# Top-32 masked attention with routed experts: maximum of the halves at the group's beginning, sums and differences apart on GpSimd, one-input merge

### What does this kernel compute?

```python
B, H, S, D = 4, 8, 576, 64            # attention
scores = q @ k.T / sqrt(D)            # for each batch and head, 576 x 576
kth = 32nd largest score of each row
p = exp(where(scores >= kth, scores, -1e9) - rowmax)
x = (p / (sum(p) + 1e-9)) @ v         # heads side by side: 4 x 576 tokens of 512
# experts: E = 8, F = 1024. A token takes its argmax expert, or the expert of the
# token before it where its local gate is at least 0.5
out = p_gate[e] * (relu(x @ w1[e]) @ w2[e])
```

### Which lines change?

The maximum of the halves of group g, which stood late in group g - 1, now stands at the beginning of group g, and right behind it the merge of group g - 1. The merge is a reduction by minimum with one input instead of an elementwise minimum of two; for that the list of the upper half is stored in rising order. GpSimd's sum and difference were made together, for group g + 2 in its step g; now the step makes the difference for g + 1 behind its three subtractions, and then the sum for g + 2. ScalarE's third `below` stands ahead of the first exponential.

```diff
-TOPS = TOPK + 1 + TOPK // 2
+MERGED = 1 + TOPK // 2
+TOPS = TOPK + MERGED
...
@@ ScalarE, step @@
                     ahead(k, 0)
                     below(r, GROUP * k)
                     below(r, GROUP * k + 1)
+                    below(r, GROUP * k + 2)
                     if k > 0 or not first:
                         take_oT(*before(r, k))
                     exponentiate(r, GROUP * k)
                     ahead(k, 1)
-                    below(r, GROUP * k + 2)
@@ VectorE @@
+            def top_at(g, j, low, rnd):
+
+                if low:
+                    return top[:, g % 2, j, TOPK + 1 + 8 * rnd:TOPK + 9 + 8 * rnd]
+                block = top[:, g % 2, j, TOPK - 8 - 8 * rnd:TOPK - 8 * rnd]
+                return bass.AP(block.tensor, block.offset + 7, [*block.ap[:-1], [-1, 8]])
+
             def best(g, j, low, rnd):
-                at = low * (TOPK + 1) + 8 * rnd
-                dve.max(top[:, g % 2, j, at:at + 8], half_at(g, j, low, rnd)).then_inc(chain, 1)
+                dve.max(top_at(g, j, low, rnd), half_at(g, j, low, rnd)).then_inc(chain, 1)
...
             def merge(g, j0=0, j1=GROUP, done=0):
 
-                a = top[:, g % 2, j0:j1, TOPK // 2 - 1:TOPK]
-                step, n = a.ap[-1]
-                a = bass.AP(a.tensor, a.offset + step * (n - 1), [*a.ap[:-1], [-step, n]])
+                both = top[:, g % 2, j0:j1, 0:MERGED]
+                both = bass.AP(both.tensor, both.offset, [*both.ap, [TOPK, 2]])
                 hold(dve, chain, CHAIN * g + (done or CHAIN))
-                dve.tensor_tensor(cuts[:, j0:j1, :], a, top[:, g % 2, j0:j1, TOPK:TOPS], ALU.min).then_inc(cuts_done, 1)
+                dve.tensor_reduce(cuts[:, j0:j1, :], both, AX.X, ALU.min).then_inc(cuts_done, 1)
...
             def first_best(g):
 
+                if g > 0:
+                    larger_halves(g)
+                    merge(g - 1)
                 if g > 1:
                     hold(dve, nmax_done, g - 1)
                 for j in range(GROUP):
                     hold(dve, upper_done, GROUP * g + (j + 1 if g == 0 else GROUP))
                     best(g, j, 0, 0)
                     if g > 0 and j == 0:
-                        merge(g - 1)
-                    if g > 0 and j == 1:
                         threshold(g - 1)
...
@@ largest @@
                     for j in range(GROUP):
                         strike(g, j, 0, 2)
-                    larger_halves(g + 1)
                     behind(g, 21)
@@ GpSimd @@
+            def sums(g):
+
+                a, b = (x.bitcast(I32) for x in halves_at(g))
+                hold(pool, evac, BIAS + GROUP * (g + 1))
+                pool.tensor_tensor(pair[:, 2 + g % 2, :, :].bitcast(I32), a, b, ALU.add).then_inc(summed, 1)
+
             def smaller_halves(g):
 
-                a, b = (x.bitcast(I32) for x in halves_at(g))
                 larger, smaller = (pair[:, at, :, :].bitcast(I32) for at in (0, 2 + g % 2))
-                hold(pool, evac, BIAS + GROUP * (g + 1))
-                pool.tensor_tensor(smaller, a, b, ALU.add).then_inc(summed, 1)
                 hold(pool, summed, g + 1)
                 hold(pool, upper_done, GROUP * (g + 1))
                 pool.tensor_tensor(smaller, smaller, larger, ALU.subtract).then_inc(lower_done, 1)
...
                     subtract(1)
                     if not final:
                         subtract(2)
+                        smaller_halves(GROUPS * r + k + 1)
                     early_moves(GROUPS * (r - 2) + k)
                     if GROUPS * r + k + 2 < TILES // GROUP:
-                        smaller_halves(GROUPS * r + k + 2)
+                        sums(GROUPS * r + k + 2)
...
+            sums(0)
             smaller_halves(0)
             biases(0, 0)
-            smaller_halves(1)
+            sums(1)
```

More of the change, by code:

```diff
@@ L104, in build @@
         top = sb("top", [P, 2, GROUP, TOPS])
-        cuts = sb("cuts", [P, GROUP, TOPK // 2 + 1])
+        cuts = sb("cuts", [P, GROUP, MERGED])
         kth = sb("kth", [P, 2, GROUP])
@@ L1020, in half_at @@
                 return pair[:, 2 + g % 2 if low else min(rnd, 1), j, :]
+            def top_at(g, j, low, rnd):
[3 more added lines that the diff above has]
+                return bass.AP(block.tensor, block.offset + 7, [*block.ap[:-1], [-1, 8]])
             def best(g, j, low, rnd):
-                at = low * (TOPK + 1) + 8 * rnd
-                dve.max(top[:, g % 2, j, at:at + 8], half_at(g, j, low, rnd)).then_inc(chain, 1)
+                dve.max(top_at(g, j, low, rnd), half_at(g, j, low, rnd)).then_inc(chain, 1)
             def strike(g, j, low, rnd):
-                at = low * (TOPK + 1) + 8 * rnd
-                dve.match_replace(half_at(g, j, low, rnd + 1), top[:, g % 2, j, at:at + 8], half_at(g, j, low, rnd),
+                dve.match_replace(half_at(g, j, low, rnd + 1), top_at(g, j, low, rnd), half_at(g, j, low, rnd),
                                   NEG).then_inc(chain, 1)
@@ L1463, in biases @@
                     hold(pool, p_done, BIAS + GROUP * (g - 1))
-                pool.tensor_scalar(nmax[:, k % 2, :], top[:, k % 2, :, 0], -1.0, None, ALU.mult).then_inc(nmax_done, 1)
+                pool.tensor_scalar(nmax[:, k % 2, :], top[:, k % 2, :, TOPK - 1], -1.0, None, ALU.mult).then_inc(nmax_done, 1)
             def before(r, k, d):
```

### Where does the old version spend its time?

The page is one execution under the profiler, slowest core; times in us unless marked ns, Lnnn a source line. Parts: engine busy times, 40 slices in busy tenths (PEclk is TensorE's granted clock), DMA queues, the critical chain, the costliest instruction groups (busy, mean ns, idle before and its releaser), DMA issues.

```text
span 948.6 us, 17046 instructions
## 1 busy us (share of the span) xinstructions
PE 776.3 (82%) x4434; PEld 416.6 (44%) x4435; DVE 740.5 (78%) x2393; ACT 513.2 (54%) x1074; POOL 518.1 (55%) x554
## 2 busy tenths in 40 slices
PE   3666777685799999766998997579998889999995
PEld 1344444444444444443444443444444444444442
DVE  7999999998989999989999999899988441110100
ACT  2766676664667677646776776477776401111110
POOL 3666676664767767547677766476776221011111
PEclk7777776866699999966999999679999999999998
DMA  3090101020147868801477678014779663755720
GB/s 126 14 406 25 52 2 52 15 89 15 61 179 297 321 237 310 343 15 60 187 299 312 248 316 325 15 60 192 273 294 353 234 237 108 306 220 203 317 78 24
DMA packets 23464, 171.19 MB, mean 180 GB/s; under 512 B 5259, under 2 KB 6539, under 8 KB 15184
## 3 DMA queue, kind: packets, MB, share of 16 engines
q10 hardware_dynamic: 6624, 96.47, 25.8%
q1 hardware_dynamic: 12912, 62.43, 17.6%
q0 software_dynamic: 3840, 11.28, 3.3%
HBM read 160.73 MB, written 10.75 MB: 181 GB/s over the span
## 4 chain that ended last, share of the span: by engine, by line
PE 41%; DVE 27%; issue 18%; ACT 6%; DMA 2%; POOL 2%; ACTq 1%; DVEq 0%; POOLq 0%; SPq 0%
DVE top L1024 13%; DVE pair L1028 9%; PE ps L573 7%; PE ps L726 7%; PE ps L731 7%; PE ps L582 7%; PE ps L476 4%; PE ps L447 4%; PE ps L437 2%; ACT p_sb L815 2%; ACT pT_sb L823 2%; DMA w_sb<-in_w 2%; POOL p_sb L1483 2%; DVE cuts L1047 1%; PE ps L566 1%
## 5 line engine op out<-in xcount | busy, mean ns | idle before, releaser
L1024 DVE MAX8 top<-pair 128x8 f32<-128x288 f32 x864 | 336.6, 444 | 0.6 <-DVE own L1272 0.3
L1028 DVE MATCH_REPLACE8 pair<-top,pair 128x288 f32<-128x288 f32 x576 | 248.5, 443 | 0.3 <-issue 0.2
L447 PE MATMUL ps<-id_sb,p_sb 128*128 128x128 f32 x720 | 127.9, 317 | 128.3 <-ACT p_sb L815 128.3
L1483 POOL TENSOR_TENSOR p_sb<-s_sb,p_sb 128x576 f32<-128x576 f32 x143 | 199.7, 1411 | 54.6 <-ACT p_sb L808 51.4
L447 PEld LDWEIGHTS ps<-id_sb,p_sb 128*128 128x128 f32 x720 | 91.8, 161 | 178.4 <-issue 177.4
L808 ACT ACTIVATE p_sb<-s_sb,edge 128x576 f32<-128x576 f32 x143 | 105.0, 766 | 84.7 <-POOL edge L1478 84.0
L1454 POOL TENSOR_TENSOR pair<-s_sb 128x864 int32<-128x864 int32 x48 | 112.2, 2337 | 61.4 <-ACT s_sb L800 61.2
L823 ACT ACTIVATE pT_sb<-ps 128x640 f32<-128x640 f32 x144 | 101.0, 701 | 76.4 <-PE ps L447 73.4
L1457 POOL TENSOR_TENSOR pair<-pair 128x864 int32<-128x864 int32 x48 | 96.8, 2017 | 66.7 <-DVE pair L1039 61.5
L437 PE MATMUL ps<-qk_sb 64*128 64x288 f32 (+1 forms) x640 | 127.6, 528 | 6.0 <-DMA qk_sb<-in_qk 4.2
L815 ACT ACTIVATE p_sb<-p_sb,nmax 128x576 f32<-128x576 f32 x144 | 110.9, 770 | 27.3 <-POOL p_sb L1483 27.2
(11 more groups left out here) (148 smaller groups left out, 773.1 us busy)
## 6 DMA issues: line engine op xcount, KB each, us to landing
w_sb<-in_w ACTq DMA_DIRECT2D x46, 2048.0 KB, 11.1
w_sb<-in_w SPq DMA_DIRECT2D x18, 2048.0 KB, 12.8
qk_sb<-in_qk SPq DMA_DIRECT2D x15, 864.0 KB, 5.8
v_sb<-in_v SPq DMA_DIRECT2D x16, 320.0 KB, 3.3
x_dram<-w_sb SPq DMA_DIRECT2D x3, 1024.0 KB, 4.8
qk_sb<-in_qk SPq DMA_DIRECT2D x2, 432.0 KB, 3.8
x_dram<-w_sb SPq DMA_DIRECT2D x1, 768.0 KB, 10.0
x_dram<-w_sb SPq DMA_DIRECT2D x6, 64.0 KB, 5.3
```

Of the source, the lines that this page charges most:

```text
L447: mm = pe.transpose(ps[:, bank + c // 4, (c % 4) * P:(c % 4 + 1) * P], p_at(n % GROUP)[:, c * P:(c + 1) * P], id_sb[:, :])
L1024: dve.max(top[:, g % 2, j, at:at + 8], half_at(g, j, low, rnd)).then_inc(chain, 1)
L1028: dve.match_replace(half_at(g, j, low, rnd + 1), top[:, g % 2, j, at:at + 8], half_at(g, j, low, rnd), NEG).then_inc(chain, 1)
L1483: pool.tensor_tensor(p_at(j)[:, 0:S], s_at((GROUP * k + j) % RING), p_at(j)[:, 0:S], ALU.subtract).then_inc(added, 1)
```

### How fast was the old version?

| | |
|---|---|
| median of 3 runs | 950.24 us (950.03 to 950.96) |
| the profiled execution: its own time | 950.36 us |
| its span | 948.6 us |
| busy: TensorE, VectorE, ScalarE, GpSimd | 776.3, 740.5, 513.2, 518.1 us |
| VectorE busy from 300 to 500 us | 191.9 us of 200 |
| VectorE busy from 750 to 948 us | 36.1 us of 198 |
| TensorE busy from 750 to 948 us | 180.3 us of 198 |
| merge (L1047): starts | first at 21.8 us, last at 732.9 us |
| merge (L1047): shortest, median, longest | 177, 190, 1816 ns |
| maximum of the halves (L1039): shortest, median, longest | 1047, 1060, 3595 ns |

### Faster or slower?

Change in run time: +9.7%.

| | before | after |
|---|---|---|
| median | 950.13 us (4 runs, 947.75 to 950.96) | 1041.71 us (4 runs, 1041.19 to 1042.98) |
| ratio to before | | 1.097 (95%: 1.0948 to 1.0993) |
| profiled execution's span | 948.6 us | 1041.2 us |
| last merge starts | 732.9 us | 828.7 us |
| from there to the end | 215.7 us | 212.5 us |

The kernel is slower by 91.6 us. All of it arises in the attention stage: the last merge starts 95.8 us later, and the rest is even 3.2 us shorter. TensorE's mean granted clock is 0.823 after and 0.883 before. In the stage behind attention, where TensorE is some nine tenths busy, it is 0.96 (850 to 1041 us) against 0.98 (750 to 948 us), and that stage isn't longer; in attention VectorE waits for GpSimd, and its waits for scores before the halves' maximum are gone, so TensorE's lower clock doesn't explain the loss.

A forecast was written before the change was run, and what follows sets the result against it. VectorE, pacing attention at 15.1 us a group, would be held by a loop of 17.1 or 16.8 us through GpSimd's difference. Over 47 groups 80 to 95 us, plus some 15 for routing, gave 1045 us, range 1018 to 1065.

The forecast's parts named there:

- VectorE's idle time: Attention stage: VectorE, wanting the low halves before GpSimd's difference is done, must idle about 3.8 us in each group.
- The loop's terms: Attention, threshold to threshold: 8.3 us to the difference's end, 8.8 to the next threshold; 17.1 us, or 16.8.
- The savings: VectorE in attention: some 23 us from the one-input merge, up to 40 from the halves' maximum at the group's beginning.
- the first term: Attention stage: the loop, against 15.1 us a group before, adds 80 to 95 us over 47 groups.
- the second: Attention stage: routing work behind VectorE's wait adds some 15 us more.
- The other side: Attention: difference comes before the low halves are wanted, no idle time, savings of about 60 us stand, 890 us; faster 0.04.

### Why was the prediction right?

**Main cause.** The change made GpSimd's difference of a group wait behind three subtractions that need the previous group's threshold, and VectorE wants that difference 4.7 us after it has begun the threshold, while it is done only 7.9 us after. This closes a loop of 16.6 us a group in which VectorE idles some 3.4 us, 140.2 us over 41 of the 47 groups. The end moves with it: behind the last merge the kernel takes 212.5 us against 215.7. With that order alone put into the old kernel the time rose from 951.1 to 1091.5 us; with it alone taken out of the changed one, it fell from 1041.7 to 942.1. With the difference one subtraction earlier, VectorE's idle time fell by 55.6 us and the time by 56.0.

**The loop's terms.** The prediction built the loop from the old timeline: 8.3 us from threshold to the difference's end, 8.8 from there to the next threshold, 17.1 or 16.8 us. Measured: 7.94 (428.24 to 436.18) and 8.67, together 16.61. Of the 0.5 us under 17.1, 0.3 is the first subtraction, which starts 1.32 us behind the edge and not 1.62, as the prediction had allowed for; the rest is that it added durations where an operation's row ends some 0.1 us behind the next one's start.

**VectorE's idle time.** Predicted 3.8 us a group, measured 3.4 to 3.5 in two groups in a row without routing work, and none in six of the 47, where routing work fills it.

**The savings.** The prediction counted 23 us for the merge and up to 40 for the halves' maximum; the rows show 22.8 and 40.8. The sizes were right, but the cause, the merge's new form and the maximum's new place, was not. With GpSimd's new order alone, merge and maximum unchanged, both rows shrank as far, to 193 and 1049 ns without a wait: they are what a VectorE slowed by the loop gets for nothing. And the two-input merge put back into the changed kernel costs nothing, 1042.2 against 1041.7 us. Of the other parts the early third Relu counted most, 38.2 us against the order alone; the new place of maximum, merge and threshold brought 11.2 to 11.7 more with either form of the merge (1053.4 to 1042.2 or 1041.7), most likely since the threshold then stands one MAX8 sooner.

**Routing, and the total.** The prediction had 80 to 95 us for the loop against a turn of 15.1 and some 15 for routing work. Measured at 16.6 us a turn the loop makes 69 to 71 us over 47 groups, and the six groups with routing work last 25.9 us more than six turns of the loop; the routing operations in them take 17.6 us more than before, as they wait for GpSimd. So the first term was too large by 10 to 25 us and the second too small by some 11. The mechanism was right; that the total came within 3.3 us, 1041.7 against 1045, is in part luck.

**The other side.** The prediction priced the kernel without the loop at 890 us. That was wrong by some 50 us: with the difference ahead of the edge and all else as changed, it took 938.0 us. The failing step of this side reckoning was to add VectorE's waits and locked operations as if each could be removed for its full length. The one-input merge alone in the old kernel saved 3.6 us of its 23: in groups with expert work, 15.48 us long before and behind, the scores then arrive as late as ever, and VectorE's waits for them rose from 16.1 to 44.7 us. What sets 15.48 us in those groups isn't settled; making scores sooner on TensorE and ScalarE lost 37.3 and 57.4 us in two kernels, and in the second TensorE's waits for ScalarE's copies of scores rose from 1.9 to 82.9 us.

**What beats both.** The changed kernel with the difference ahead of the edge and the two-input merge took 936.6 us, 1.6% under the kernel before (ratio 0.9841, 0.9825 to 0.9858); with the one-input merge 938.0 (0.9876, 0.9854 to 0.9899). The two aren't told apart: their runs overlap, 934.8 to 937.8 and 937.3 to 940.3.

### What carries over to other kernels?

- Before an operation is moved behind others on an in-order engine, write down who waits for it and what those others wait for. If the two meet, it is a loop, and its length is the sum of its rows; compare that with the present time of one turn.
- A wait or a locked operation on the busiest engine is worth its length only if nothing arrives late right behind it. Look at the next wait in the same group: the gain can come back there as a longer wait. One part undone and one part alone tell more than the row's total.
- An edit off the critical path can be worth five times as much once a loop runs through it: the early Relu brought 7.5 us in the old kernel and 38.2 in the loop.

### What did the runs show of the hardware?

A VectorE operation with two inputs in SBUF and a GpSimd operation of two inputs took turns: the 51-element merge took 0.19 us when GpSimd was idle, and 1.81 us when begun 0.27 us into a 2.02 us difference, ending with it. The other way round, GpSimd's sum, begun at 306.39 beside the halves' maximum of 306.35, took 2.91 us in place of 2.03:

```profile
306.39 2.91 POOL L1454 TENSOR_TENSOR pair<-s_sb 128x864 int32<-128x864 int32 x1 [1.41 <-ACT s_sb L800]
```

MAX8, MATCH_REPLACE8 and the reduction kept their times beside GpSimd. In the changed kernel three MAX8 took 1.18 us at 430.50 beside the subtractions and a MATCH_REPLACE8 0.44 us at 432.51, and with GpSimd idle six MAX8 took 2.25 us at 441.12 and a MATCH_REPLACE8 0.44 at 439.90, so that one MAX8 begins some 0.36 us behind the other either way; the one-input merge alone in the old kernel took 0.24 us at 309.08, beside a difference begun at 308.80. The Trainium skill, "SBUF — State Buffer", section "Who interferes with whom", says that a VectorE instruction with two SBUF inputs contends with a GpSimd instruction that reads SBUF, that one with at most one SBUF input, outside the modes that use two ports, doesn't, and that the order of issue decides who blocks: by that rule, the traces agree. In the version with the difference ahead of the edge the two-input merge is issued just before the difference, and takes 0.20 us there in groups without late scores.

Two rows go beyond the two-input case. A TENSOR_SCALAR of 128x5, with one input, was held as well: 0.86 us at 472.56 in the changed kernel, ending at 473.42 with GpSimd's third subtraction (473.38), and 0.17 us at 846.18 with GpSimd idle. And a two-input routing operation begun at 453.35, while GpSimd worked on an indirect transfer (452.99 to 454.04), took 2.79 us instead of 0.17: it ended only with the sum that GpSimd began behind the transfer (454.06 to 456.09), though it had begun first. The same came again at 661.54, with 2.77 us; which rule gives GpSimd's sum the turn there stays open.
